# A sparse-expert kernel followed by an MLP: the MLP's entry goes by feature chunks, the last product is copied out ahead of the rest of the weight splits

### What does this kernel compute?

```python
def _moe_ref(x, expert_emb, tau, w1, w2):
    ...
    expert_idx = np.argmax(logits, axis=1)
    ...
    for e in range(E):                       # 8 experts, 512 -> 1024 -> 512
        mask = expert_idx == e
        h = np.maximum(x[mask] @ w1[e], 0.0)
        out[mask] = gate_w[mask, None] * (h @ w2[e])

def _moe2_ref(x, w_in, w_out):               # 512 -> 2048 -> 512
    h = x @ w_in
    g = np.maximum(0.01 * h, h)
    return (g @ w_out).astype(np.float32)
```

### What does the change do?

The MLP's input is loaded in four chunks of 128 features for all 512 tokens, instead of four tiles of 128 tokens for all features, and is transposed and split by such chunks. The first two chunks are transposed ahead; the other two are transposed between the first hidden matmuls. In the experts, ScalarE copies out the product after chunk 11 of the splits instead of after chunk 15, and GpSimd scatters ahead of its chunk 13. The waits of TensorE for the last weight splits come after the first transposes. On VectorE the slot table of the blocks comes after the first block's subtraction instead of before it.

```diff
             def load_y(tb):
-                for t in range(TB // P):
-                    src = y_tokens[bass.ds(tb * TB + t * P, P), :]
-                    sp.dma_start(y_in[:, t, :], src).then_inc(y_in_done[t], 16)
+                for c in range(CD):
+                    src = y_tokens[bass.ds(tb * TB, TB), c * P:(c + 1) * P].rearrange("(t p) d -> p t d", p=P)
+                    sp.dma_start(y_in[:, :, c * P:(c + 1) * P], src).then_inc(y_in_done[c], 16)
...
                         gather_block(k + 2)
-                        next_weights((9, 13))
+                        next_weights((9,))
                         scatter_block(k)
+                        next_weights((13,))
...
-                        next_weights(range(6, 16))
+                        next_weights(range(6, 12))
                         act.wait_ge(y_done, k + 1 + AHEAD)
                         act.wait_ge(y_stored, k * 16 + DMA_AHEAD)
                         act.activation(y_sb[:, :], y_ps[:, :], ACT.Copy).then_inc(yev_done, 1)
+                        next_weights(range(12, 16))
...
                 with act.If(tb < N // TB - 1):
-                    y_high(tb + 1)
+                    y_high(tb + 1, (0, 1))
...
                     act.activation(o_sb[:, t, :], out_ps[t][:, :], ACT.Copy, scale=gate_c[:, t:t + 1]).then_inc(o_act, 1)
+                with act.If(tb < N // TB - 1):
+                    y_high(tb + 1, (2, 3))
...
+            def y_transposed(tb, chunks):
+                for c in chunks:
+                    pe.wait_ge(y_in_done[c], tb * 16 + 16)
+                    pe.wait_ge(ylo_done, tb * CD + max(c - 1, 0) + AHEAD)
+                    for t in range(TB // P):
+                        mm = pe.transpose(yT_ps[c % 2][:, t * P:(t + 1) * P], y_in[:, t, c * P:(c + 1) * P], ident[:, :])
                     mm.then_inc(ytr_done, 1)
...
                 for c in range(CD):
+                    if f == 0:
+                        pe.wait_ge(ylo_done, tb * CD + c + 1 + AHEAD)
+                        if c < 2:
+                            y_transposed(tb, (c + 2,))
                     at = slice(c * F2 + f * P, c * F2 + (f + 1) * P)
...
-            for piece in range(4):
-                pe.wait_ge(split_done[piece], 4 * E + AHEAD)
             total = pe.value_load(itab[0:1, 2 * E:2 * E + 1], min_val=E, max_val=MAXB)
             pe.wait_ge(yev_done, total + 1)
             pe.wait_ge(xlo_done, total + 1)
-            y_transposed(0)
+            y_transposed(0, (0, 1))
+            for piece in range(4):
+                pe.wait_ge(split_done[piece], 4 * E + AHEAD)
...
-                            y_transposed(tb + 1)
+                            y_transposed(tb + 1, (0, 1))
...
                 dve.drain().then_inc(table_done, 1)
-                for step in range(5):
-                    slots_of_blocks(step)
-                    dve.drain()
-                dve.drain().then_inc(slots_done, 1)
...
             x_low(0)
+            for step in range(5):
+                slots_of_blocks(step)
+                dve.drain()
+            dve.drain().then_inc(slots_done, 1)
...
                 dve.tensor_scalar(o_sb[:, 3, :], out_ps[3][:, :], gate_c[:, 3:4], None, ALU.mult).then_inc(o_dve, 1)
+                with dve.If(tb < N // TB - 1):
+                    y_low(tb + 1, (2, 3))
```

More of the change, by code:

```diff
@@ L229, in attn_moe_mlp @@
         y_done, yev_done, y_stored = sem("y_done"), sem("yev_done"), sem("y_stored")
-        y_in_done = [sem(f"y_in_done{t}") for t in range(TB // P)]
+        y_in_done = [sem(f"y_in_done{c}") for c in range(CD)]
         ytr_done, yhi_done, ylo_done = sem("ytr_done"), sem("yhi_done"), sem("ylo_done")
@@ L712, in _, with y_high @@
             act.wait_ge(y_stored, total * 16 + DMA_AHEAD)
-            def y_high(tb):
-                for t in range(TB // P):
-                    act.wait_ge(ytr_done, tb * 4 + t + 1)
+            def y_high(tb, chunks):
+                for c in chunks:
+                    act.wait_ge(ytr_done, tb * CD + c + 1)
                     act.wait_ge(g_done, tb * CF2 + AHEAD)
-                    act.activation(yT_hi[:, :, t * P:(t + 1) * P],
-                                   yT_ps[t % 2][:, :].rearrange("p (c t) -> p c t", c=CD), ACT.Copy).then_inc(yhi_done, 1)
-            y_high(0)
+                    act.activation(yT_hi[:, c, :], yT_ps[c % 2][:, :], ACT.Copy).then_inc(yhi_done, 1)
+            y_high(0, range(CD))
             with act.Fori(0, N // TB) as tb:
@@ L1060, in _ @@
             pe.wait_ge(xlo_done, total + 1)
-            y_transposed(0)
+            y_transposed(0, (0, 1))
+            for piece in range(4):
+                pe.wait_ge(split_done[piece], 4 * E + AHEAD)
             with pe.Fori(0, N // TB) as tb:
-                pe.wait_ge(ylo_done, tb * 4 + 4 + AHEAD)
                 mlp_hidden(tb, 0)
@@ L1541, in _, with y_low @@
             dve.wait_ge(gathered, total * 16 + 32)
[L1543 to L1550, removed]
+            def y_low(tb, chunks):
+                for c in chunks:
+                    dve.wait_ge(yhi_done, tb * CD + c + 1)
+                    dve.tensor_tensor(yT_lo[:, c, :], yT_ps[c % 2][:, :], yT_hi[:, c, :].bitcast(F32),
+                                      ALU.subtract).then_inc(ylo_done, 1)
+            y_low(0, range(CD))
             with dve.Fori(0, N // TB) as tb:
@@ L1563, in _ @@
                 with dve.If(tb < N // TB - 1):
-                    y_low(tb + 1)
+                    y_low(tb + 1, (0, 1))
                 dve.wait_ge(stored, tb * 64 + DMA_AHEAD)
```

### What did one profiled run look like?

How to read it: one execution, slowest core, us unless ns; L and a number is a source line. 1 busy time by engine, 2 the same in 40 slices (tenths; PEclk the granted TensorE clock), 3 DMA queues, 4 the chain that set the end, 5 groups by cost and what they waited for, 6 DMA issues and landing times.

```text
span 665.3 us, 10594 instructions
## 1 busy us (share of the span) xinstructions
PE 609.7 (92%) x3094; PEld 489.8 (74%) x3095; DVE 312.8 (47%) x810; ACT 286.9 (43%) x591; POOL 144.9 (22%) x233
## 2 busy tenths in 40 slices
PE   1999988975899999999999479999999999999997
PEld 1877766754788877877878358888788888788886
DVE  3566677675782174568263633333432222422222
ACT  1566656650872274577274433333322222422222
POOL 4011122122562264476354500000000000000000
PEclk9999999995999999999999869999999999999999
DMA  6166645533493163849345380000030000100001
GB/s 250 61 222 234 225 143 193 187 97 97 144 330 125 47 221 121 273 177 337 116 164 183 96 315 1 0 1 0 1 126 0 0 0 0 63 0 0 0 0 63
DMA packets 33505, 76.77 MB, mean 115 GB/s; under 512 B 2936, under 2 KB 9080, under 8 KB 32960
## 3 DMA queue, kind: packets, MB, share of 16 engines
q1 hardware_dynamic: 30384, 66.32, 28.6%
q0 software_dynamic: 2800, 9.18, 4.2%
q10 hardware_dynamic: 288, 0.88, 0.4%
HBM read 65.36 MB, written 11.01 MB: 115 GB/s over the span
## 4 chain that ended last, share of the span: by engine, by line
PE 69%; issue 9%; DVE 7%; POOLq 5%; POOL 3%; ACT 2%; DVEq 2%; DMA 2%; SPq 0%; ACTq 0%
PE bank L974 18%; PE bank L975 17%; PE bank L976 17%; PE bank L783 4%; PE bank L796 3%; PE bank L764 2%; PE bank L823 2%; PE bank L824 2%; POOLq L526 1%; DVE p_sb L1161 1%; POOL x_blk L503 1%; PE bank L998 1%; DMA tau_f<-in_tau 1%; PE bank L1032 1%; PE bank L833 1%
## 5 line engine op out<-in xcount | busy, mean ns | idle before, releaser
L1559 DVE TENSOR_TENSOR g_sb<-g_sb,bank 128x512 f32<-128x512 f32 x48 | 33.0, 688 | 145.3 <-ACT g_sb L730 145.3
L730 ACT ACTIVATE g_sb<-bank 128x512 f32<-128x512 f32 x48 | 28.7, 598 | 151.4 <-PE bank L976 151.2
L974 PE MATMUL bank<-yT_hi,hiA 128*128 128x512 f32 x192 | 75.6, 394 | 1.5 <-DVE yT_lo L1547 1.5
L974 PE MATMUL bank<-hiB,gT_hi 128*128 128x512 f32 x192 | 75.4, 393 | 0.6 <-DVE gT_lo L1561 0.5
L975 PE MATMUL bank<-yT_lo,hiA 128*128 128x512 f32 x192 | 75.4, 393 | 0.0
L976 PE MATMUL bank<-yT_hi,loA 128*128 128x512 f32 x192 | 75.2, 392 | 0.0
L975 PE MATMUL bank<-loB,gT_hi 128*128 128x512 f32 x192 | 74.8, 390 | 0.0
L976 PE MATMUL bank<-hiB,gT_lo 128*128 128x512 f32 x192 | 74.8, 390 | 0.0
L1499 DVE TENSOR_TENSOR loB<-raw,hiB 128x512 fp32r<-128x512 f32 x64 | 54.3, 885 | 24.2 <-ACT hiB L660 23.9
L1499 DVE TENSOR_TENSOR loA<-raw,hiA 128x512 fp32r<-128x512 f32 x48 | 43.9, 962 | 15.7 <-ACT hiA L660 15.4
L1161 DVE CUSTOM_DVE_ANT_0 p_sb<-bank,mask 128x288 f32<-128x288 f32 (+1 forms) x96 | 37.5, 428 | 27.6 <-PE bank L783 24.0
(11 more groups left out here) (211 smaller groups left out, 1220.2 us busy)
## 6 DMA issues: line engine op xcount, KB each, us to landing
raw<-in_w SPq DMA_DIRECT2D x32, 1024.0 KB, 6.4
v_flat<-in_v SPq DMA_DIRECT2D x8, 584.0 KB, 7.3
raw<-in_w_in SPq DMA_DIRECT2D x4, 1024.0 KB, 5.0
raw<-in_w_out SPq DMA_DIRECT2D x4, 1024.0 KB, 8.2
vT_sb<-in_vT SPq DMA_DIRECT2D x8, 448.0 KB, 6.0
k_sb<-in_kT SPq DMA_DIRECT2D x7, 480.0 KB, 4.5
x_tokens<-xc SPq DMA_DIRECT2D x24, 128.0 KB, 1.9
y_in<-y_tokens SPq DMA_DIRECT2D x12, 256.0 KB, 4.0
```

Source lines behind the costliest of these rows:

```text
L974: pe.matmul(ps, lhs_hi, rhs_hi, start=first_, stop=False)
L1559: dve.tensor_tensor(g_sb[f % 2][:, :], g_sb[f % 2][:, :], g_ps[f % 2][:, :], ALU.max).then_inc(leaky_done, 1)
```

### How long did it take before?

| what | before |
|---|---|
| median of 3 runs | 666.22 us (665.26 to 672.82) |
| profiled execution, its own time | 666.97 us |
| span of the trace | 665.3 us |
| PE busy (TensorE matmul) | 609.7 us, 92% of the span |
| VectorE / ScalarE / GpSimd busy | 47% / 43% / 22% |
| mean granted TensorE clock | 0.972 |
| granted clock from 384.4 to 390.6 us | 0.50 |
| granted clock from 390.6 to 398.13 us | 0.77 |

### What did the forecast say?

TensorE was taken to bound the kernel, with gains where it idles or runs at half clock. 666.2 - 3.9 (MLP entry) - 2.2 (later token blocks) + 2.2 (slot table) = 662.3; predicted 662.0 us, range 657.5 to 666.5.

### Faster or slower?

Run time went up by 1.0%.

The changed kernel takes 674.56 us (median of 20 runs, 672.36 to 679.04) against 668.31 us for the kernel before (20 runs, taken alongside). The medians differ by 6.3 us; the ratio worked out from all runs is 1.0103, with an interval of 1.0084 to 1.0121. So the kernel is slower by 6 to 7 us, where 3.9 to 4.2 us less were forecast. The profiled execution took 675.76 us, its span is 674.1 us. The two profiles differ by more than the medians, by 8.8 us, since the one of the kernel before (666.97 us) lies 1.3 us under its median and the one after 1.2 us over it.

What follows compares the result with a forecast made beforehand.

Steps and rivals of the forecast that it cites:

- With the product copied out as soon as it ends and the split put behind: Between experts and MLP: the last scatter should issue near 376.4 instead of 378.67, 2.3 us won.
- The way named as the strongest to a slower end: First expert's new wait lowers the clock (1.8 us), token load doubles (2.8 us), spread transposes wait for output copies: 668 us.
- Entry to the MLP: From experts to MLP: earlier scatter and transposes by chunks, less slower token pieces, win 3.9 us.
- The smaller pieces of the load: At the MLP entry: 512-byte pieces of the tokens land later than rows of 2 KB, 0.7 us lost.
- The entry by chunks: At the MLP's start: first product follows after about 1.5 us of transposes and 1.4 us copy and subtraction, instead of 6.15.
- Later token blocks: At the MLP's two later token blocks: spreading the 16 transposes takes about 1.1 us from each, 2.2 us won.
- Slot table behind the first subtraction: First expert block: later table delays second gather, norms and gate exponentials, so the first ReLU comes late; about 2.2 us lost.

### Why was the prediction wrong?

The forecast was 662.0 us with a range of 657.5 to 666.5; 674.56 us were measured, and the sign was wrong.

**The main cause.** The change puts GpSimd's last subtraction of a weight split (chunk 13) behind the scatter. Where an expert has only one block, that lands in the next expert's first block, back to back with GpSimd's first subtraction there and beside VectorE's last ones (chunks 14 and 15, themselves later because ScalarE now copies the product out first). VectorE's two subtractions took 2.46 and 1.78 us instead of 0.69 us each, one of the next three 1.77 us, and the low part of the hidden values was queued behind all of them. TensorE stood 3.63 us in one such block and 3.58 us in another, and ran behind the first wait for 6.5 us at about 0.52 of its full clock. The two blocks grew from 12.84 to 19.21 us and from 13.09 to 17.80 us: 11.1 us. With the old order of both engines put back the kernel took 665.94 us; with the new order alone in the kernel before it took 676.51 us; with only GpSimd's half put back 669.26 us, with only ScalarE's half 674.24 us (there it was the next expert's first three subtractions that GpSimd's stretched, to 5.93 us); with chunk 13 subtracted by VectorE instead, 667.93 us, with the blocks at 14.5 us each.

The Trainium skill, "GPSIMD Engine Reference", section "Key points", says that GpSimd shares its SBUF interfaces with VectorE and contends with instructions that have two SBUF inputs. VectorE's subtractions of weight chunks are of that kind, and the traces agree: 0.69 us alone, 2.46 and 1.78 us beside GpSimd.

**The step that failed.** "With the product copied out as soon as it ends and the split put behind" was priced as a gain of 2.3 us ahead of the MLP and as nothing anywhere else. The same code runs in every expert's first block, and there it cost 11.1 us. The sum had no term for where the postponed split lands in the next block, nor a check for experts with a single block. The profile before showed both halves of it: weight splits in two blocks running (VectorE's subtractions for the next expert begin at 183.75 us, as those of the block before end), and a subtraction of VectorE that took 3.20 us beside GpSimd's, at a place where nobody waited for it. The way named as the strongest to a slower end was another one. Of its three parts only the clock came true: behind the new wait at the first expert it was 0.51 from 173.6 to 176.7 us. The load of the tokens did not double, and the transposes of the later token blocks waited for nothing.

**The terms that held.** Entry to the MLP: from the last expert product to the first output product it was 398.13 - 374.36 = 23.8 us before and 409.13 - 389.26 = 19.9 us after, 3.9 us won as forecast. That the sum came out is partly luck, for its parts did not. The scatter is issued 2.5 us earlier behind the last product (4.31 us before, 1.81 after) where 2.3 were forecast. The smaller pieces of the load, priced at 0.7 us without a row behind it, cost 0.2: from the load's issue to the first transpose it took 3.2 us instead of 3.0. Together these are the 2.28 us by which TensorE's wait fell (10.10 to 7.82). The entry by chunks then brought the other 1.6 us, where 2.3 were forecast.

Later token blocks: 6.1 us were won from the last expert product to the end, 3.9 of them at the entry, so 2.2 us, as forecast.

Slot table behind the first subtraction: 2.2 us lost were forecast, and putting the table back alone took 2.3 us off (672.27 us). Here too the path was not quite the one forecast. TensorE's wait for the first ReLU was 4.46 us, where about 1.5 to 2.3 follow from the forecast, and two smaller waits in the same block gave part of it back (2.36 to 1.51 us and 1.84 to 0.47 us). By the two traces the block is 3.3 us longer.

**The sum as it should have been.** 668.3 - 3.9 - 2.2 + 2.3 + 11.1 = 675.6 us, against 674.56 measured. The 2.3 is a difference of medians, the others are read from one execution of each kernel.

### What carries over to other kernels?

An operation postponed so that a last result leaves earlier lands in the first work of the next round; look for the shortest round, here an expert with one block, where no slack takes it up. When work is moved on one engine, see what runs beside it on the other: two elementwise engines that read the same memory may stretch each other, and what is queued behind them in program order pays. Such stretching can be free in one place (3.20 us for one subtraction in the kernel before) and dear in another. A part of a change that runs at every iteration but is meant for the last one is priced at every iteration.

### What did the runs show of the hardware?

- VectorE's subtraction of 128x512 fp32 from two SBUF operands took 0.69 us alone. Beside GpSimd's subtractions it took 1.78 and 2.46 us in the changed kernel and 3.20 us in the kernel before, where two of GpSimd's ran back to back for 2.55 us.
- VectorE's subtraction of the hidden values, of the same size but with one operand in PSUM, stayed between 0.68 and 0.69 us in all 32 of either kernel, also where GpSimd's ran beside it (186.08 us in the kernel before).
- After TensorE had stood 3.63 us its granted clock over the next 6.5 us was 0.52. With the new order alone in the kernel before, the same wait of 3.63 us was followed by 0.74 over 6.5 us. After a wait of 1.71 us at the same place it stayed at 1.00.
- With the slot table moved, the first gathered block was awaited 4.9 to 5.2 us by TensorE in all such runs, with the table in its old place 4.1 to 4.3 us. The later landing gives back what the earlier first subtraction could have won; its cause was not tried.
